# A fused attention and expert kernel: one more wide group in the first expert, and weight splitting ordered behind the scaling of the probabilities

### What does this kernel compute?

```python
mask = (rel >= 0) & (rel < 128)
scores = np.where(mask, scale * q @ k.T + slopes * -abs(rel), -1e9)
attn = exp(scores - max(scores)); attn = attn / (sum(attn) + 1e-9)
x = (attn @ v) laid out as (2304, 512)
p = domain_probs / (sum(domain_probs) + 1e-9)
for e in range(4):
    h = np.maximum(x @ w1[e], 0.0)          # 512 -> 1024
    out += p[:, e:e + 1] * (h @ w2[e])      # 1024 -> 512
```

### What does the change do?

The last two rounds of the first expert (768 tokens) become one wide group, number s = 0 of now ten. Its w1 quads are loaded a second time, as a matrix of their own, and made in the one round that is left between the attention and the wide groups: quad 0 after hidden tile 0, quad 1 after hidden tile 4, quad 2 and quad 3 among the output tiles of the round. That group has nothing to add its output to, so it loads no accumulator. The quads of expert 1 are now made during this group, as those of experts 2 and 3 are during the last group of the expert before. The first four w2 chunks of an expert are loaded ahead of the accumulators. In the first ten attention steps GpSimd now waits for the scaling of the probabilities (L964) before it splits its weights of the step, and the vector engine's split of a token tile (`group_lo`) stands behind the step's outputs.

```diff
 WIDE_TILES = WIDE // P
-LATER = (NEXP - 1) * WIDES
+
+LATER = 1 + (NEXP - 1) * WIDES
 QUADS = FT // 2
...
-        def chunk_of(e, which, c):
-            return (2 * e + (which == "w2")) * CHUNKS + c
+
+        MATRICES = [(0, "w1"), (0, "w2"), (0, "quads")]
+        MATRICES += [(e, kind) for e in range(1, NEXP) for kind in ("quads", "w2")]
+
+        def chunk_of(e, kind, c):
+            return MATRICES.index((e, kind)) * CHUNKS + c
...
-            at = chunk_of(e, "w1", q * STAGES)
+            at = chunk_of(e, "quads", q * STAGES)
             return range(at, at + STAGES)
...
             m, at = divmod(c, CHUNKS)
-            if m % 2 == 0 and m > 0:
+            e, kind = MATRICES[m]
+            if kind == "quads":
                 q, i = divmod(at, STAGES)
                 at = (q + QUADS * (i // 2)) * PER_TILE + i % 2
-            return m // 2, m % 2, slice(at * CHUNK, (at + 1) * CHUNK)
+            return e, kind == "w2", slice(at * CHUNK, (at + 1) * CHUNK)
...
-        ROUNDS = GROUPS
+        ROUNDS = GROUPS - WIDE // GROUP
...
         def later(s):
-            return 1 + s // WIDES, s % WIDES
+            return (0, WIDES - 1) if s == 0 else (1 + (s - 1) // WIDES, (s - 1) % WIDES)
...
-        def quads_beside(r):
-
-            return range(QUADS // 2 * (r - BESIDE), QUADS // 2 * (r - BESIDE + 1)) if r < BESIDE + 2 else ()
+        def quads_beside(f):
+
+
+            return {0: (0,), QUADS: (1,)}.get(f, ())
...
-                return GROUPS + s * 2 + t // TILES
+                return ROUNDS + s * 2 + t // TILES
...
             for r in range(BESIDE, ROUNDS):
-                for q in quads_beside(r):
-                    for c in quad_chunks(1, q):
+                for q in range(QUADS):
+                    if q == QUADS // 2:
+                        for k in range(HALF_K):
+                            load_x(0, k)
+                    for c in quad_chunks(0, q):
                         load_chunk(c)
-                if r == ROUNDS - 1:
-                    for k in range(HALF_K):
-                        load_x(0, k)
                 for t in range(TILES):
...
                 e, g = later(s)
-                for t in range(TILES):
+                w2_chunks = [c for f in range(FT) for c in tile_chunks(e, "w2", f)] if s > 0 and g == 0 else []
+                for c in w2_chunks[:STAGES]:
+                    load_chunk(c)
+                for t in range(TILES) if s > 0 else ():
                     load_acc(s, t)
...
                     load_x(s + 1, 0)
-                if g == 0:
-                    for f in range(FT):
-                        for c in tile_chunks(e, "w2", f):
-                            load_chunk(c)
+                for c in w2_chunks[STAGES:]:
+                    load_chunk(c)
                 for q in new_quads(s)[:QUADS - 1]:
...
                     store_acc(s, t)
-                    if t + TILES < WIDE_TILES:
+                    if s > 0 and t + TILES < WIDE_TILES:
                         load_acc(s, t + TILES)
...
             def quad_lo(e, q):
-                n = ((e - 1) * QUADS + q) * 7
+                n = (e * QUADS + q) * 7
                 srcs = [(i, stage[at][:, :], stage_free[at]) for i, at in W_RAW]
...
-                pool.wait_ge(w_sum_done, len(W_SUMS) * ((e - 1) * QUADS + q + 1))
+                pool.wait_ge(w_sum_done, len(W_SUMS) * (e * QUADS + q + 1))
                 srcs += [(i, w_sum(i), stage_free[2] if i == W_SUMS[0] else wc_sums_split) for i in W_SUMS]
...
                     k_low(j + 2)
+                if 0 < j < ALONE and FIRST_CHUNKS[j]:
+
+                    pool.wait_ge(scaled[UNITS - 1], j)
                 for c in FIRST_CHUNKS.get(j, ()):
...
                     weights_lo(c)
-            for e in range(1, NEXP):
+            for e in range(NEXP):
                 for q in range(QUADS):
...
-                need(act, m_done[M4], ((e - 1) * WIDES - 1) * QUADS + q + 1)
+                if e > 0:
+                    act.wait_ge(m_done[M4], (e - 1) * WIDES * QUADS + q + 1)
                 for i, at in W_RAW:
...
             def quad_sums_hi(e, q, some=range(len(W_SUMS))):
-                n = (e - 1) * QUADS + q
+                n = e * QUADS + q
                 for m in some:
...
                     hidden_hi(f, r, h_after[f % len(h_after)])
-                    if f % QUADS == QUADS - 1:
-                        for q in quads_beside(r)[f // QUADS:f // QUADS + 1]:
-                            quad_hi(1, q)
-                            quad_sums_hi(1, q)
+                    for q in quads_beside(f):
+                        quad_hi(0, q)
+                        quad_sums_hi(0, q)
                 for k in range(KT) if r + 1 < ROUNDS else ():
...
                 x_hi(0, k)
+                quad_hi(0, QUADS // 2 + k)
+                quad_sums_hi(0, QUADS // 2 + k)
             for s in range(LATER):
...
-                dve.wait_ge(stage_hi[s], c // STAGES + 1 - e * QUADS)
+                dve.wait_ge(stage_hi[s], c // STAGES + 1 - (e + 1) * QUADS)
                 dve.tensor_tensor(dst[:, cols], stage[s][:, :], hi[:, cols].bitcast(F32), ALU.subtract)\
...
                 a11, a12, a21, a22 = [stage[at][:, :] for at in range(STAGES)]
-                n = ((e - 1) * QUADS + q) * len(W_SUMS)
-
-                if e == 1 and q == 0:
+                n = (e * QUADS + q) * len(W_SUMS)
+
+                if e == 0 and q == 0:
                     dve.wait_ge(k_lo_done, NHEAD - RAW)
-                need(dve, wc_sums_split, ((e - 1) * QUADS + q) * (len(W_SUMS) - 1))
+                need(dve, wc_sums_split, (e * QUADS + q) * (len(W_SUMS) - 1))
                 for c in quad_chunks(e, q):
...
                 dve.wait_ge(y_later_ready[t % 2], s * TILES + t // 2 + 1)
-                dve.wait_ge(acc_in[t % TILES], 16 * (s * 2 + t // TILES + 1))
+                if s == 0:
+                    dve.wait_ge(acc_kept[t % TILES], 16 * (ROUNDS + t // TILES))
+                    dve.tensor_scalar(ps[:, :], y_later[t % 2][:, :], share[:, own:own + 1], None, ALU.mult)\
+                       .then_inc(acc_later[t % 2], 1)
+                    return
+                dve.wait_ge(acc_in[t % TILES], 16 * ((s - 1) * 2 + t // TILES + 1))
                 dve.scalar_tensor_tensor(ps[:, :], y_later[t % 2][:, :], share[:, own:own + 1], ps[:, :],
...
                 hook(j - 1, 2, piece)
-                for r, k in group_tiles(j - 1):
+                for r, k in group_tiles(j - 1) if j >= ALONE else ():
                     group_lo(r, k)
...
+
+                for r, k in group_tiles(j - 1) if j < ALONE else ():
+                    group_lo(r, k)
                 if j == SHARES_AT:
...
                     hidden_lo(f, r, h_after[f % len(h_after)])
-                    if f % QUADS == QUADS - 1:
-                        for q in quads_beside(r)[f // QUADS:f // QUADS + 1]:
-                            quad_sums(1, q)
+                    for q in quads_beside(f):
+                        quad_sums(0, q)
                 for k in range(KT) if r + 1 < ROUNDS else ():
...
                         x_sums_lo(0, t)
+                    if t == 0:
+                        quad_sums(0, QUADS // 2)
                     add(t, r, y_after[t])
+            quad_sums(0, QUADS // 2 + 1)
             for s in range(LATER):
...
                     n = s * QUADS + q
-                    if g == 0:
+                    if s == 0 or g == 0:
                         for c in quad_chunks(e, q):
                             pe.wait_ge(stage_free[c % STAGES], c // STAGES + 1)
-                        pe.wait_ge(wc_sums_split, (len(W_SUMS) - 1) * ((e - 1) * QUADS + q + 1))
+                        pe.wait_ge(wc_sums_split, (len(W_SUMS) - 1) * (e * QUADS + q + 1))
                     a_bank, b_bank, c_bank = quad_banks[n % 2]
...
```

### Where does the old version spend its time?

One profiled execution on the slowest core, in us unless ns is written; L12 is line 12 of the kernel. 1 busy time (PEld: TensorE's weight loads), 2 busy tenths in 40 slices (PEclk: granted clock), 3 DMA queues, 4 the chain that ended last, 5 costly groups with the idle time before them and its releaser, 6 DMA issues.

```text
span 899.5 us, 14241 instructions
## 1 busy us (share of the span) xinstructions
PE 884.3 (98%) x5063; PEld 789.1 (88%) x5063; DVE 510.7 (57%) x1295; ACT 366.6 (41%) x990; POOL 160.4 (18%) x182
## 2 busy tenths in 40 slices
PE   8999999999999999999999999999999999999998
PEld 6679899898989989889898899898897998998986
DVE  7877878776445266725547547347178275363431
ACT  5786555553324135414236244144074162241320
POOL 4456433330134000000016200000052100000000
PEclk9899999999999999999999999999999999999999
DMA  7675454441311223230331442222333423213102
GB/s 241 197 238 192 153 186 120 142 140 55 119 64 42 94 71 129 82 130 1 117 127 37 141 148 80 89 83 71 104 107 106 153 71 118 94 25 105 47 36 71
DMA packets 55083, 97.21 MB, mean 108 GB/s; under 512 B 6067, under 2 KB 26662, under 8 KB 55014
## 3 DMA queue, kind: packets, MB, share of 16 engines
q1 hardware_dynamic: 50982, 79.79, 27.2%
q10 hardware_dynamic: 4032, 16.52, 5.8%
HBM read 72.63 MB, written 23.65 MB: 107 GB/s over the span
## 4 chain that ended last, share of the span: by engine, by line
PE 82%; DMA 6%; DVE 5%; POOL 2%; issue 2%; ACT 1%; SPq 1%; DVEq 0%; ACTq 0%; POOLq 0%
PE bank L1219 32%; PE bank L1201 19%; PE bank L1163 11%; PE bank L1154 10%; DMA stage<-w 4%; PE bank L1120 3%; PE bank L1135 3%; PE bank L1093 2%; POOL wc_lo L590 2%; PE bank L1080 1%; DMA acc_dram<-acc 1%; DVE probs L894 1%; DVE probs L964 1%; DMA inv_dram<-probs 1%; PE bank L1143 0%
## 5 line engine op out<-in xcount | busy, mean ns | idle before, releaser
L1201 PE MATMUL bank<-xc_hi,wc_hi 128*128 128x384 f32 x504 | 169.8, 337 | 3.3 <-ACT snap L656 3.0
L1219 PE MATMUL bank<-w_hi,hs_hi 128*128 128x512 f32 x432 | 168.3, 389 | 1.2 <-DVE hs_lo L838 1.2
L1201 PE MATMUL bank<-xc_lo,wc_hi 128*128 128x384 f32 x504 | 168.6, 334 | 0.0
L1201 PE MATMUL bank<-xc_hi,wc_lo 128*128 128x384 f32 x504 | 168.5, 334 | 0.0
L1219 PE MATMUL bank<-w_hi,hs_lo 128*128 128x512 f32 x432 | 168.4, 390 | 0.0
L1219 PE MATMUL bank<-w_lo,hs_hi 128*128 128x512 f32 x432 | 168.3, 390 | 0.0
L656 ACT ACTIVATE snap<-bank 128x384 f32<-128x384 f32 x108 | 52.8, 489 | 228.5 <-PE bank L1201 228.3
L846 DVE SCALAR_TENSOR_TENSOR acc<-bank,share,acc 128x512 f32<-128x512 f32 x54 | 40.4, 748 | 138.4 <-PE bank L1219 138.4
L590 POOL TENSOR_TENSOR wc_lo<-stage,wc_hi 128x256 fp32r<-128x256 f32 x36 | 28.2, 811 | 429.1 <-DVE w_sums L795 429.1
L1201 PEld LDWEIGHTS bank<-xc_hi,wc_hi 128*128 128x128 f32 x504 | 94.6, 188 | 7.3 <-ACT snap L656 4.8
L838 DVE SCALAR_TENSOR_TENSOR hs_lo<-snap,hs_hi 128x384 fp32r<-128x384 f32 x108 | 63.3, 586 | 60.6 <-ACT hs_hi L666 59.0
(11 more groups left out here) (97 smaller groups left out, 1398.7 us busy)
## 6 DMA issues: line engine op xcount, KB each, us to landing
stage<-w SPq DMA_DIRECT2D x128, 128.0 KB, 2.8
qk_raw<-qk ACTq DMA_DIRECT2D x28, 576.0 KB, 4.4
acc_dram<-acc SPq DMA_DIRECT2D x54, 256.0 KB, 2.0
acc<-acc_dram SPq DMA_DIRECT2D x54, 256.0 KB, 2.8
xs<-x_dram SPq DMA_DIRECT2D x16, 768.0 KB, 5.2
v_raw<-va SPq DMA_DIRECT2D x32, 160.0 KB, 4.0
x_dram<-x SPq DMA_DIRECT2D x4, 1152.0 KB, 6.1
out<-acc SPq DMA_DIRECT2D x18, 256.0 KB, 2.0
```

The source lines that it names most:

```text
L1201: last = pe.matmul(ps[:, 0:GROUP], wt[:, w], xt[:, at], start=first and k == 0 and m == 0, stop=k == HALF_K - 1 and m == 2, skip_group_che ...
L1219: last = pe.matmul(y_later[t % 2][:, :], ht[:, h], wt[:, f * DM:(f + 1) * DM], start=at == 0 and m == 0, stop=at == FT - 1 and m == 2)
```

### What were the times without the change?

| | before |
|---|---|
| time, median of three (lowest to highest) | 903.48 us (901.69 to 906.0) |
| the profiled execution, its own time | 901.71 us |
| its span in the profile | 899.5 us |
| PE, busy in the span | 884.3 us (98%) |
| DVE, busy | 510.7 us (57%) |
| ACT, busy | 366.6 us (41%) |
| POOL, busy | 160.4 us (18%) |
| granted TensorE clock, mean of the span | 0.996 of full speed |

### Did it help?

The kernel needs nearly the same time, 0.49% less.

| | before | after |
|---|---|---|
| time, median | 902.7 us (13 runs on the chip of the comparison) | 899.63 us (13 runs, 895.75 to 901.55) |
| ratio, 95% interval | | 0.9951 [0.9929, 0.9972], about 4.4 us less |
| span of the profiled execution | 899.5 us | 897.8 us |
| PE instructions, busy | 5063, 884.3 us | 5039, 879.7 us |
| POOL busy | 160.4 us | 184.7 us |

What follows compares the result with a forecast made beforehand. The prediction took the matrix engine to bound the kernel where the first expert changes, and the vector engine to pace the early steps. It summed 1.5 + 2.0 - 0.5 + 2.5 = 5.5 us, from 903.48 to 898.0 us, between 893.0 and 902.5.

Steps and rivals of the forecast that it cites:

- The new wide group gives 1.5 us: First expert's last two rounds: 66.1 us become one wide group of 64.6 us that also prepares the next expert's quads.
- its four quads cost a wait of 0.5: Start of the new wide group: 0.5 us allowed for a wait, subtracted from the gains.
- The count: Two rounds of 66.1 us against an undisturbed wide group of 61.9: 4.2 us less, 24 matmuls at 0.174 us.
- Four quads in one round fit: Last round before the wide group: 3.4 us of vector engine idle time takes one quad's sums and part of another's.
- 2.5 us from the early steps: Waits ahead of the first expert: at most 0.56 us from each of some seven steps, part lost elsewhere, 2.5 us gained.
- 2.0 us from loading w2 earlier: First wide groups behind a late w2 load: about 0.7 us back in each of three, 2.0 us in all.

### Why was the prediction right on the time and wrong on its parts?

The prediction was 898.0 us from 903.48, 5.5 us less; measured were 899.63 us and a ratio of 0.9951 [0.9929, 0.9972], about 4.4 us less. The direction held and the time lies in the range of 893.0 to 902.5. That the sum held is luck: a loss that was not foreseen and two gains that were too small nearly cancelled.

**The main cause of the measured outcome** is that in the early steps GpSimd starts to split weights only behind the vector engine's scaling of the probabilities, and that w2 is loaded ahead of the accumulators; the wide group takes part of that back. Each alone, against the kernel before: GpSimd's wait 0.9947 [0.9922, 0.9971], with the token tile's split moved as well 0.9953 [0.9931, 0.9975]; the load order 0.9952 [0.9926, 0.9978]; the wide group 1.0026 [1.0003, 1.0048] and again 1.0032 [1.0006, 1.0057]. The product 0.9953 x 0.9952 x 1.0026 is 0.9931, inside the interval of the whole, near its lower end; that the three parts simply add up is not shown closer than that.

**The new wide group gives 1.5 us, and its four quads cost a wait of 0.5: the step that failed.** The count was right: 24 matmuls of 384 columns fewer, 4.2 us at 0.174 us each, less what making the next expert's quads costs. But alone the wide group made the kernel 2.4 to 2.9 us slower, where the two terms together made it 1.0 us faster. In the changed kernel the stretch from the end of the attention to expert 1 grew from 99.1 to 104.3 us. It holds a wait of 3.4 us for xc_lo, then a stretch in which TensorE was granted 0.51 of full speed, the level of 1.2 GHz (268 to 275 us; the first 18 matmuls took 5.9 us, from 268.92 to 274.85, where 18 at 0.174 us are 3.1, so 2.8 us were lost), and before that a wait of 1.8 us for h_lo.

**Four quads in one round fit, since the vector engine had 3.4 us idle.** This is where the loss came in. The spare time was counted with the durations of the kernel before, in which GpSimd stood still at the end of the last round:

```profile
322.84 0.55 DVE L806 TENSOR_TENSOR x_sums<-xs_first 128x384 f32<-128x384 f32 x1
...
324.37 1.49 DVE L817 TENSOR_TENSOR xc_lo<-xs_first,xc_hi 128x384 fp32r<-128x384 f32 x3
```

In the new order it makes low parts there. The vector engine's sums of token blocks then take 1.09 us in place of 0.55, and one lot of three xc_lo 3.10 us in place of 1.49; over the two token tiles that is about 5 us (2.0 and 1.6 for the sums, 1.6 for xc_lo), more than the 1.9 us that one quad's sums of 1.5 leave of the 3.4. With GpSimd's subtractions of two quads cut to 8 of 256 columns, the sums were back at 0.55 us, the wait was gone, and the kernel took 895.09 us, 4.5 us less than the changed kernel (ratios to the kernel before of 0.9901 and 0.9951). So the wait and its clock are this collision's, not the shorter time for the loads. Even so the wide group does not bring its 1.5 us: the two other parts alone come to 0.9953 x 0.9952 = 0.9905, and 0.9901 is only 0.4 us below that, which is within the noise.

The Trainium skill, GPSIMD Engine Reference, section Key points, says that GpSimd shares its SBUF interfaces with VectorE and contends with DVE instructions in a 2-port perf mode or with two SBUF inputs. The trace agrees: the sums, with two SBUF inputs, doubled from 0.55 to 1.09 us; in the wide group, with GpSimd at work from 285.04 to 288.84 us, two additions onto snap, each with one input in PSUM, took 1.01 us together (one alone takes 0.55), and the subtraction before them, with both inputs in SBUF, took 1.12 us where the same operation at 305.50 us, with GpSimd idle, took 0.55:

```profile
284.39 1.12 DVE L851 SCALAR_TENSOR_TENSOR hs_lo<-snap,hs_hi 128x384 fp32r<-128x384 f32 x1 [1.04 <-ACT hs_hi L678]
285.43 1.01 DVE L845 TENSOR_TENSOR snap<-bank,snap 128x384 f32<-128x384 f32 x2
...
285.04 3.80 POOL L598 TENSOR_TENSOR wc_lo<-w_sums,wc_hi 128x256 fp32r<-128x256 f32 x4
```

**The wait of 1.8 us for h_lo was not foreseen at all.** The vector engine takes its work in the order of the program. Quad 0's sums stand right behind hidden tile 0, and their chunks landed late, so that the engine stood 5.9 us with the next h_lo behind them:

```profile
233.12 0.56 DVE L987 SCALAR_TENSOR_TENSOR h_lo<-bank,h_hi 128x384 fp32r<-128x384 f32 x1 [0.74 <-ACT h_hi L705]
239.61 0.43 DVE L803 TENSOR_TENSOR w_sums<-stage 128x256 f32<-128x256 f32 x1 [5.93 <-DMA stage<-w]
```

No run moved those sums to a later tile, so it stays open what this costs in the changed kernel. Its chain to the start of the wide group does not go through the matrix engine's wait, but it begins with the same late load: quad 0's chunk, GpSimd's low parts of it, then the load of quad 1 and the vector engine up to 268.9 us.

```profile
236.10 3.38 DMA stage<-w
...
241.25 2.82 POOL wc_lo L598 x4
...
244.45 2.44 DMA stage<-w
```

With GpSimd's subtractions cut the chain does go through the wait, and there it cost 1.8 us and 1.8 more by the lower clock behind it. With the collision gone that kernel takes 99.7 us from the end of the attention to expert 1, against 99.1 before; without these 3.6 us it would be 96.1, an estimate that no run has tried.

**2.5 us from the early steps: right in kind, too small.** The prediction read the collision from two scalings (1.86 against 1.30 us) and multiplied by seven, less a part. With GpSimd's wait as the only change the kernel took 898.98 us against 902.88, 3.9 us less by the medians and 4.8 by the ratio. The first scaling, which it did not look at, took 3.10 us before and 1.30 us without the collision. It also left out a second operation that the collision stretches, the addition onto the row sums just ahead of each scaling (first line before, with GpSimd at work; second line in the changed kernel, without):

```profile
40.37 0.57 DVE L908 SCALAR_TENSOR_TENSOR sums_eps<-sums 128x5 f32<-128x5 f32 x1
...
43.30 0.15 DVE L926 SCALAR_TENSOR_TENSOR sums_eps<-sums 128x5 f32<-128x5 f32 x1
```

Over the nine heads the scalings took 15.9 us and these additions 3.3 to 3.4 in two executions with the old order and full clock, and 13.6 and 1.7 us with GpSimd held back: 4.0 us less, which is about what the last scaling starts earlier (3.7 to 3.9 us). In the profiled execution of the changed kernel only 2.2 us of this was to be seen, because the store and load back of the inverses took 11.5 us and PE waited 2.5 us for them; with only the early steps changed (the wait and the moved split) they took 10.1 us, and the round behind the attention started 5.2 us earlier than before. Over all profiled executions that round starts at 232.7 to 235.0 us with the old order and at 227.3 to 230.5 us with the new.

**2.0 us from loading w2 earlier: right in kind, too small.** It was taken as 0.7 us for each of three groups. Alone it brought the first groups of the three experts from 63.9, 62.6 and 62.4 us to 61.9, 3.2 us in all by the rows, and 4.3 us by the ratio of 0.9952. What it ended is a wait of the scalar engine for w2 (3.5 us), behind which the matrix engine stood 1.7 us; in two other executions with the old load order a lower clock followed such a wait, and the group took 65.5 and 65.6 us.

### What carries over to other kernels?

Spare time on VectorE is counted with the durations that its operations will have beside what GpSimd does in the new order, not with those of the old one; a look at whether GpSimd is idle in that stretch of the old trace tells which. Where an operation waits for a load, what the program has behind it on the same engine waits too (here 5.9 us on the vector engine and 3.5 us on the scalar engine), so loads for the next operation in line go ahead of loads that are needed later. Parts of a change that touch different stages are priced one at a time: here the largest part of the edit cost 2.4 to 2.9 us, and two small changes of order beside it brought about 4 us each by the ratios.

### What did the runs show of the hardware?

The store of one head's inverses (2.5 KB) and their load back (144 KB) took between 10.0 and 12.0 us in seven profiled executions, with the two orders of the early steps (GpSimd's split ahead of the scaling or behind it) mixed over the range. The three longest, 11.5 us and more, are those of the three kernels with the wide group, though up to there the transfers are issued in the same order in all; whether this is chance is not shown. In those above 11 us PE waited 2.3 to 2.5 us for the head behind it; in those below, 0.3 to 1.1 us. Between the kernel with only the early steps changed and the changed kernel, whose stores begin within 0.05 us, this leg and what follows it make 3.0 us at the start of the round behind the attention, so a single profile can hide or show that much of an early gain.

A wait of TensorE of 1.8 us at the same place was followed by a granted clock of 0.65 (244 to 248 us) in the run with GpSimd's subtractions cut short, and by full clock in the changed kernel. Behind the longer wait, of 3.4 us, the changed kernel's matmuls of 384 columns started 0.32 us apart at a granted clock of 0.51, and 0.174 us apart once it was full. The Trainium skill, TensorE: Matmul & The Clock Gate, section What's actually happening, has the two levels of 1.2 and 2.4 GHz. At one column a cycle, which is an estimate, 384 columns are 0.32 us at the one level, as the trace has it, and 0.16 us at the other, a little under the measured 0.174.
